# Down projection of the first unit taken block by block, with the last w_out pieces split in one run

## The diff under test

`down` of unit 0 runs in plain order, all four quarters of a column block before the next block, where before it ran quarter by quarter over all six blocks; so the accumulation flags of unit 0 become those of the other units. The gate of the last unit, its rows and the two turns get other places in the stream of TensorE. ScalarE splits pieces 10 to 15 of w_out before the four parts of g, and evicts the logits after the first eviction of y. VectorE makes the scales and all four `g_full` first, then pieces 10 to 15, then the four `g_lo`.

```diff
--- before.py
+++ after.py
@@ -669,16 +669,10 @@
                     if u == NU - 1 and f >= 3:
                         wout_hi(2 * f - 6)
                         wout_hi(2 * f - 5)
-            wout_hi(10)
-            wout_hi(11)
-            g_hi(NU - 1, 0)
-            g_hi(NU - 1, 1)
-            wout_hi(12)
-            g_hi(NU - 1, 2)
-            g_hi(NU - 1, 3)
-            for a in range(13, NPIECE):
+            for a in range(10, NPIECE):
                 wout_hi(a)
-            logits_evict(NU - 1)
+            for j in range(4):
+                g_hi(NU - 1, j)
 
             def yT_evict(u, m):
                 act.wait_ge(s_G2, 3 * u + m + 1)
@@ -708,6 +702,8 @@
                         wait(act, s_ws, j)
                         act.activation(abs_out, stage_part(0, j * EW // 4, EW // 4), ACT.Abs, accum_out=w1_sums[:, j:j + 1]).then_inc(s_ws, 1)
                 yT_evict(u, 0)
+                if u == 0:
+                    logits_evict(NU - 1)
                 y_evict(u, 0)
                 yT_evict(u, 1)
                 y_evict(u, 1)
@@ -1020,21 +1016,13 @@
                 if u == NU - 1:
                     wout_lo(8)
                     wout_lo(9)
-            wout_lo(10)
             g_scales(NU - 1)
-            g_full(NU - 1, 0)
-            g_full(NU - 1, 1)
-            wout_lo(11)
-            g_full(NU - 1, 2)
-            g_full(NU - 1, 3)
-            g_lo(NU - 1, 0)
-            wout_lo(12)
-            g_lo(NU - 1, 1)
-            g_lo(NU - 1, 2)
-            wout_lo(13)
-            g_lo(NU - 1, 3)
-            wout_lo(14)
-            wout_lo(15)
+            for j in range(4):
+                g_full(NU - 1, j)
+            for a in range(10, NPIECE):
+                wout_lo(a)
+            for j in range(4):
+                g_lo(NU - 1, j)
 
             total = [0]
 
@@ -1394,8 +1382,7 @@
                 for k in range(4 * quarter, 4 * quarter + 4):
                     for j, (z, g) in enumerate(((0, gH), (0, gL), (1, gH))):
                         last = pe.matmul(out, w_split[:, k, z, m * 128:(m + 1) * 128], g[u][:, k, :],
-                                         start=(k == 0 and j == 0 and (u > 0 or m % 2 == 0)),
-                                         stop=(k == KF - 1 and j == 2 and (u > 0 or m % 2 == 1)))
+                                         start=(k == 0 and j == 0), stop=(k == KF - 1 and j == 2))
                 if n % 8 == 7:
                     last.then_inc(s_G2, 1)
 
@@ -1411,14 +1398,15 @@
                                             yT[:, 2 * m2 + m, c * TP:(c + 1) * TP], ident)
                 last.then_inc(s_yt, 1)
 
-            for quarter in range(4):
-                for m in range(KD):
-                    down(0, 4 * m + quarter)
-                    if quarter == 2 and m == 1:
-                        gate(NU - 1)
-                    if quarter == 2 and m == 4:
-                        gate_rows(NU - 1)
-            turn(0, 0)
+            for n in range(24):
+                down(0, n)
+                if n == 11:
+                    turn(0, 0)
+                    gate(NU - 1)
+                if n == 14:
+                    gate_rows(NU - 1)
+                if n == 18:
+                    turn(0, 1)
 
 
             pe.wait_ge(s_rt, 7)
@@ -1447,8 +1435,6 @@
                 u = phase + 1
                 for r in range(ROUNDS):
                     count(phase, r)
-                    if u == 1 and r == 0:
-                        turn(0, 1)
                     down(u, 3 * r)
                     count_satisfied(phase, r)
                     down(u, 3 * r + 1)
```

## What the kernel has to compute

```python
# attention with a tanh cap, then two feed-forward layers
scores = cap * np.tanh(scale * np.matmul(q, k.transpose(0, 1, 3, 2)) / cap)
attn = softmax(scores); x = np.matmul(attn, v)        # 4 x 12 heads, 448 rows, 64 columns
# layer 1: x is [1792, 768], w_in [768, 2048], w_out [2048, 768]
h = x @ w_in
r = np.maximum(h, 0.0)
g = r * r
y = g @ w_out
# layer 2: every row goes to one of 8 experts of capacity 224, by the sorted gate logits
logits = y @ w_gate
flat = logits.flatten()
order = np.argsort(-flat)
for idx in order:
    tok, e = (int(idx) // E, int(idx) % E)
    if assigned[tok] >= 0 or counts[e] >= cap:
        continue
    assigned[tok] = e
    counts[e] += 1
for e in range(E):
    mask = assigned == e
    out[mask] = np.maximum(y[mask] @ w1[e], 0.0) @ w2[e]
```

## Baseline

| | before |
|---|---|
| time, median of 3 | 1155.66 us (1154.35 to 1156.92) |
| profiled execution, its own time | 1154.35 us |
| its span | 1152.6 us |
| TensorE busy, matmuls | 1061.0 us, 92% |
| VectorE busy | 832.1 us, 72% |
| ScalarE busy | 626.7 us, 54% |
| GpSimd busy | 212.6 us, 18% |
| `up` matmuls, L1329 | 2304, 223.7 us |
| `down` matmuls, L1396 | 2304, 240.2 us, mean 260 ns |
| chain that ended last | PE 66%, DVE 16%, ACT 8%, issue 7% |

### One profiled run, no edit

How to read it: one execution, slowest core, us unless ns; L and a number is a source line. 1 busy time by engine, 2 the same in 40 slices (tenths; PEclk the granted TensorE clock), 3 DMA queues, 4 the chain that set the end, 5 groups by cost and what they waited for, 6 DMA issues and landing times.

```text
span 1152.6 us, 25377 instructions
## 1 busy us (share of the span) xinstructions
PE 1061.0 (92%) x9683; PEld 850.2 (74%) x9683; DVE 832.1 (72%) x1742; ACT 626.7 (54%) x994; POOL 212.6 (18%) x346
## 2 busy tenths in 40 slices
PE   4998799999989999999989999999984699999997
PEld 2443344444449899999989999999974688889885
DVE  2999899999986766665674556456566698998971
ACT  3887599989956333333451110111315587878872
POOL 2544344454430000000000000000001112222201
PEclk9999899999989999999999999999996899999999
DMA  3651111112006000000420000003319167676501
GB/s 75 177 155 49 48 49 48 56 49 63 17 25 212 1 2 1 2 1 2 152 70 25 26 6 21 26 25 135 130 29 369 33 243 266 254 266 251 172 13 48
DMA packets 56995, 103.52 MB, mean 90 GB/s; under 512 B 6224, under 2 KB 34640, under 8 KB 56912
## 3 DMA queue, kind: packets, MB, share of 16 engines
q1 hardware_dynamic: 54352, 91.33, 23.4%
q0 software_dynamic: 2560, 11.01, 3.1%
HBM read 91.32 MB, written 11.01 MB: 89 GB/s over the span
## 4 chain that ended last, share of the span: by engine, by line
PE 66%; DVE 16%; ACT 8%; issue 7%; POOL 1%; DMA 1%; ACTq 0%; DVEq 0%; SPq 0%; POOLq 0%
PE psum L1329 18%; PE psum L1396 15%; PE psum L1517 7%; PE psum L1503 6%; PE psum L1266 5%; PE psum L1278 4%; PE psum L1287 4%; ACT arena L727 2%; DVE arena L872 2%; DVE arena L1195 2%; PE psum L1439 2%; DVE arena L1189 2%; ACT arena L609 2%; DVE arena L839 1%; PE psum L1298 1%
## 5 line engine op out<-in xcount | busy, mean ns | idle before, releaser
L1396 PE MATMUL psum<-arena 128*128 128x224 f16 x2304 | 240.2, 260 | 0.0
L1329 PE MATMUL psum<-arena 128*128 128x224 f16 x2304 | 223.7, 259 | 0.0
L1329 PEld LDWEIGHTS psum<-arena 128*128 128x128 f16 x2304 | 220.0, 98 | 2.9 <-issue 1.7
L1396 PEld LDWEIGHTS psum<-arena 128*128 128x128 f16 x2304 | 214.6, 98 | 2.4 <-issue 0.4
L491 POOL TENSOR_SCALAR arena<-arena 112x448 f32<-112x448 f32 x192 | 121.7, 646 | 174.7 <-DVE arena L862 174.7
L609 ACT ACTIVATE arena<-arena 112x448 f32<-112x448 f32 x192 | 143.7, 752 | 4.3 <-DVE arena L874 4.1
L1287 PEld LDWEIGHTS psum<-arena 112*112 112x112 f32 x768 | 75.5, 137 | 86.6 <-POOL arena L491 53.0
L1503 PE MATMUL psum<-arena 128*128 128x224 f16 x1152 | 114.9, 263 | 15.9 <-DVE arena L1203 15.9
L1517 PE MATMUL psum<-arena 128*112 128x384 f16 x768 | 127.1, 326 | 0.4 <-issue 0.4
L1503 PEld LDWEIGHTS psum<-arena 128*128 128x128 f16 x1152 | 111.9, 99 | 19.1 <-issue 14.2
L1195 DVE SCALAR_TENSOR_TENSOR arena<-arena 128x1536 f16<-128x1536 f16 (+1 forms) x64 | 112.3, 1814 | 14.3 <-ACT arena L727 14.0
(11 more groups left out here) (211 smaller groups left out, 1166.0 us busy)
## 6 DMA issues: line engine op xcount, KB each, us to landing
arena<-moe_w SPq DMA_DIRECT2D x16, 3072.0 KB, 13.5
arena<-moe_w_out SPq DMA_DIRECT2D x32, 384.0 KB, 3.9
arena<-moe_w_in SPq DMA_DIRECT2D x16, 384.0 KB, 5.2
arena<-q SPq DMA_DIRECT2D x24, 224.0 KB, 2.8
arena<-k SPq DMA_DIRECT2D x24, 224.0 KB, 3.0
arena<-v SPq DMA_DIRECT2D x24, 224.0 KB, 2.6
y_rows<-arena SPq DMA_DIRECT2D x16, 336.0 KB, 3.2
arena<-y_rows,arena POOLq DMA_INDIRECT x16, 4.6
```

The lines of the kernel that those rows point to most:

```text
L1329: last = pe.matmul(out, w_split[:, f, z, k * 128:(k + 1) * 128], x[u % 2][:, k, :], start=(k == 0 and m == 0), stop=(k == KD - 1 and m == 2))
L1396: last = pe.matmul(out, w_split[:, k, z, m * 128:(m + 1) * 128], g[u][:, k, :], start=(k == 0 and j == 0 and (u > 0 or m % 2 == 0)), stop= ...
```

## Timing with the edit

Change in run time: +1.3%.

| | before | after |
|---|---|---|
| time, median | 1155.01 us (1154.09 to 1156.92, 4 runs) | 1170.82 us (1169.81 to 1171.61, 4 runs) |
| ratio, 95% interval | | 1.0134 [1.0116, 1.0152] |
| span of the profiled execution | 1152.6 us | 1168.3 us |
| TensorE busy | 1061.0 us, 92% | 1063.9 us, 91% |
| waits of TensorE for a split piece of w_out | none | 18.1 us, 3 times, longest 11.4 |

What follows compares the result with a forecast made beforehand. TensorE was taken as the bound, waiting for split pieces of w_out and making up nothing later. The first count comes 15.9 us later, less 1.2 given back: net 14.7 us, forecast 1170.3 us, range 1166 to 1174.

Steps and rivals of the forecast that it cites:

- The main cause: Down projection of unit 0: TensorE asks for all four quarters in the first column block, standing from about 583.6 to 595.0, then until 603.3.
- The pace of the pieces: ScalarE and VectorE split w_out in turn, one piece every 2.08 us; piece 11 ends near 595.0, piece 15 at 603.3.
- What follows the last piece: TensorE from piece 15 to the first count: products 24.4 us, gate 0.9, rows and two turns 1.4, clock about 1.5.
- the lower clock: TensorE's matmuls behind the stop run at granted clock 0.50 (1.2 GHz), costing about 1.5 us by estimate.
- the other terms: Behind the last piece on TensorE: 21 products 24.4 us, the gate 0.9, its rows and two turns 1.4.
- What is given back: One turn with its 0.72 us wait no longer follows the first count, saving 1.2 us in all.
- That nothing absorbs it: After the stage, from 686 on for instance, TensorE is busy throughout at full clock, so the loss is not made up.
- The gate: Gate of the last unit: its old 4.53 us wait vanishes, as low parts of g are ready near 607.6.
- the sum: First count moves from 615.55 to near 631.4, 15.9 us later, less 1.2 for the turn: net 14.7 us.
- The strongest opposite case: Pieces ready when asked for: only the 4.53 wait, its slow clock of about 1.3 and 0.72 vanish, about 1149 us; faster 0.03.

## Looking back

### Why the prediction was right

**The main cause.** Before TensorE can use a piece of the weight w_out, ScalarE and VectorE must split it into a high and a low part. The down projection of unit 0 is 24 products of twelve matmuls, each over four of the 16 pieces. The change makes TensorE ask for all 16 pieces within its first four products, while the pieces become ready at a pace of their own, one per 2.08 us. Going block by block it stood 11.38 us for piece 11 and 5.90 us for piece 15, where going quarter by quarter it had enough other products to do. With the order of the products put back, the splitting on VectorE and ScalarE left as changed and the gate even later, the kernel took 1155.90 us against 1154.78 before, and the change 1170.82. That is the cause as shown by undoing it; it isn't the order in which VectorE and ScalarE split, since with that alone put back the kernel still took 1169.07 us.

**The pace of the pieces.** The prediction took 1.02 us of VectorE and 1.06 us of waiting for ScalarE per piece, because both engines work in one place in turn, and put piece 11 near 595.0 and piece 15 at 603.3. TensorE went on at 594.68 and 603.00; the whole trace is 0.44 us early there, so the interval from the first product was right within 0.2 us. The short wait for piece 7, 0.81 us, is not named in the prediction and adds nothing, since without it TensorE would have stood as much longer for piece 11. The estimate held because it was a chain of instructions whose durations the trace before already had. The scale factors of g (the squared positive part of the hidden values) and the 4.3 us in which VectorE makes g itself belong into that chain: with the last six pieces split ahead of them, the stage from the first product to the first count of the routing was 4.03 us shorter and the time 1165.63 us. Such an order eases the loss and doesn't undo it.

**What follows the last piece.** Forecast 28.1 us (21 products, the gate, its rows, two turns, the lower clock), measured 28.40 (603.00 to 631.40). The lower clock was put at 1.5 us, by an estimate, and the other terms add up to 26.7. With the waits filled by unused matmuls the granted clock stayed at 1.00 and the same stretch took 26.45 us, so the clock cost 1.95 here and the other terms were 0.25 too high. The cost of the clock isn't one number: the 108 matmuls behind the last piece took 10.52 us with filled waits, and 11.87, 12.16, 12.48 and 12.84 in the four traces with a stop, 1.4 to 2.3 us more. That the forecast of this term came so close is partly luck. The Trainium skill, "TensorE: Matmul & The Clock Gate", "What's actually happening", says that the array's default is the throttled state and that activity releases it, with 1.2 and 2.4 GHz as the two levels; the traces agree: the granted clock was 0.50 from 588.0 us to the end of the wait of 11.38 us, 0.50 in and behind that of 5.90 us, and 1.00 when both are filled.

**What is given back.** The second turn of unit 0 (the transposition of two finished column blocks) and its wait of 0.72 us left the first routing phase: 1.2 us forecast, 1.33 measured (242.49 against 243.82 us from the first count to the last turn).

**That nothing absorbs it.** The prediction said that TensorE is busy throughout the routing and makes up nothing. From 631 to 666 us it was busy 34.75 of 35 us after the change, and the shift of the first count reaches the end of the routing, less the turn that was given back: the last turn of the routing moves from 859.37 to 873.89, by 14.52 us, which is -0.44 ahead of the stage, 16.29 in it and -1.33 behind it.

**The gate.** The prediction said that the gate would stop waiting and that this lies inside the sum. It does: the gate's wait of 4.53 us is gone, though it starts 14.76 us later than before. The strongest opposite case, a gain to 1149 us, needed the pieces to be ready when asked for. They were not, by 18.1 us in all.

**Outside the sum.** The forecast of 1170.3 us met 1170.82 closer than the method allows, by luck. The parts that weren't touched differed by -0.44 us ahead of the stage and +1.18 us behind the routing, and in later runs the first product of such kernels started between 577.98 and 579.50. The +1.18 us is the first up projection of the experts, which took 16.64 us at a granted clock of 0.58 in its first 6.5 us, where before it took 15.41 at 0.77; no term of the sum has it. The stage and routing alone, 16.29 - 1.33 = 14.96 us against 14.7 forecast, are the fair comparison.

### What to carry to other kernels

When a loop order is changed, write down for each step which input it asks for and when, next to the times at which the producer delivers them: the largest gap between the two, not the amount of work, is what the order costs. Here the last piece is asked for after three products, 3 x 1.16 = 3.5 us, and comes 23.15 us after the first product began: 19.7 us, of which 18.1 are seen as waits. The 4.53 us that the old order waited for the gate go off against them. An order that walks the contraction outermost hides a slow producer of weights, at the price of keeping the sums of all six column blocks open at once. And before counting a reordering on the producer's side as a gain or a loss, check whether the consumer needs its first or its last item: here the old mix of pieces and g gave waits of 9.26 and 8.73 us where the new one gave 11.38 and 5.90, in a stage of the same length within 0.1 us.

### What was not expected of the hardware

The same instructions ahead of the change ended at different times: the first product started at 580.29, 579.85, 579.50, 578.59, 578.32, 578.25, 578.06 and 577.98 us in eight traces. In the window from 300 to 345 us, where the attention part ends, the granted clock was 0.92 in the first two of them, 0.96 in the third and 1.00 in the other five. A difference of 2 us between two profiles of this kernel can thus come from a part that neither changed, which is why stages are compared here from an instruction that both have.

The two waits also showed what a stop costs when the clock falls in it: 108 matmuls of 224 columns took 12.48 and 12.16 us behind it in two runs of the change and 10.52 us at full clock. Short waits did it too in one place. With the product order put back, the 72 matmuls after a wait of 0.88 us took 7.07 us, 98 ns each, at a granted clock of 1.00. But behind two waits of 1.21 and 2.39 us, with one turn of 0.65 us between them and the first count of 0.59 us behind, twelve matmuls took 2.42 us instead of 1.32, at a granted clock of 0.50.
